# Even slots take the first half of the expert-sorted tiles, odd slots the second half

## What was changed

The sorted order of tiles stays, and so do the rows of sorted_y. What changes is which slot takes which tile. Among the 9 early slots, slot 0, 2, 4, 6, 8 take tiles 0 to 4, and slots 1, 3, 5, 7 take tiles 5 to 8. Among the 22 late slots, the first, third, ... take tiles 0 to 10, and the second, fourth, ... tiles 11 to 21. The constant that lists the slots now holds the tile of each slot, and the store to sorted_y uses the tile's row.

```diff
--- before.py
+++ after.py
@@ -47,12 +47,20 @@
         self.EARLY = self.NT - 2 * self.B
         self.NS1 = self.EARLY - self.E + 1
         self.NS2 = self.NS - self.NS1
+        Consts.ORDER = self.ORDER = [self.tile(j) for j in range(self.NS)]
         self.CAP = self.N + P
         self.ROWS = self.E * self.CAP + self.NS2 * P
         self.YROW = self.DM + 16
 
+    def tile(self, j):
+
+        if j < self.NS1:
+            return j // 2 + j % 2 * ((self.NS1 + 1) // 2)
+        return (j - self.NS1) // 2 + (j - self.NS1) % 2 * ((self.NS2 + 1) // 2)
+
 
 class Consts:
+    ORDER = []
 
 
     def __init__(self, NT, E):
@@ -85,7 +93,7 @@
             a[:, cs.FIRST:cs.FIRST + P] = -1.0 * (below.T | (row == col))
     a[:, cs.ONES:cs.ONES + P] = 1
     a[:, cs.FALL:cs.FALL + E] = E - np.arange(E)
-    a[:, cs.SLOT:cs.SLOT + cs.NS] = np.arange(cs.NS)
+    a[:, cs.SLOT:cs.SLOT + cs.NS] = cs.ORDER
     a[:, cs.REGION:cs.REGION + E] = np.arange(E) * (NT + 1) * P
     a[:, cs.LANE] = np.arange(P)
     return a
@@ -1316,6 +1324,9 @@
                 turn_x(j + 1)
             down(j)
 
+    def row(j):
+        return (sh.ORDER[j] + (NS1 if j >= NS1 else 0)) * P
+
     @block.scalar
     def _(act):
         def take_xt(j):
@@ -1375,7 +1386,7 @@
             if j + 1 < NS:
                 high_w2(j + 1, 1)
             act.wait_ge(s_ys, j + 1)
-            act.dma_start(sorted_y[j * P:(j + 1) * P, :], ys[:, j % 2]).then_inc(s_store[j % 2], 16)
+            act.dma_start(sorted_y[row(j):row(j) + P, :], ys[:, j % 2]).then_inc(s_store[j % 2], 16)
 
     @block.vector
     def _(dve):
@@ -1389,7 +1400,7 @@
 
         tok = [per_token[:, i] for i in range(9)]
         region = cst[:, cs.REGION:cs.REGION + E]
-        slot = cst[:, cs.SLOT:cs.SLOT + NS2]
+        slot = cst[:, cs.SLOT + NS1:cs.SLOT + NS]
 
         def low_w2(j, half):
             dve.wait_ge(s_w2_hi, 2 * j + half + 1)
```

## The program it belongs to

```python
x = attention(q, k, v, beta)                    # N, D = 3072, 384
expert_idx = np.argmax(xn @ en.T / tau, axis=1) # E = 8 experts
for e in range(E):
    mask = expert_idx == e
    h = np.maximum(x[mask] @ w1[e], 0.0)        # w1: 8 x 384 x 1024
    out[mask] = gate_w[mask, None] * (h @ w2[e])# w2: 8 x 1024 x 384
h = np.maximum(out @ w_in, 0.0)                 # 384 x 2048
return h * h @ w_out                            # 2048 x 384
```

## Where the time went without the edit

| | |
|---|---|
| time, median of 3 | 1152.6 us (1149.52 to 1153.92) |
| the profiled execution, its own time | 1151.17 us |
| its span | 1149.4 us |
| PE busy | 1076.5 us (94%) |
| DVE busy, ACT busy, POOL busy | 676.5 us (59%), 587.4 us (51%), 326.9 us (28%) |
| up matmuls L1286, first and last start | 433.1 us, 743.6 us |
| idle of PE before L1286, all slots | 4.4 us, of it 3.8 with no releaser that the profile shows |
| all DMA traffic | 131.21 MB |
| weight loads issued | 62, of 1536 KB each where they are made |
| DMA busy share and GB/s, slices 17 to 20 of 40 | 0.9 each; 390, 396, 388, 395 |

### One profiled run, no edit

How to read it: one execution, slowest core, us unless ns; L and a number is a source line. 1 busy time by engine, 2 the same in 40 slices (tenths; PEclk the granted TensorE clock), 3 DMA queues, 4 the chain that set the end, 5 groups by cost and what they waited for, 6 DMA issues and landing times. The chain is left out here.

```text
span 1149.4 us, 25530 instructions
## 1 busy us (share of the span) xinstructions
PE 1076.5 (94%) x10428; PEld 840.3 (73%) x10428; DVE 676.5 (59%) x1393; ACT 587.4 (51%) x1229; POOL 326.9 (28%) x296
## 2 busy tenths in 40 slices
PE   2799999999999989999999899969999999999998
PEld 1488888888888879999999899935555555555554
DVE  4588887888888736665557556734343434344333
ACT  2367776677776644545656555623332433333332
POOL 3566667767677731200002100031010000000000
PEclk9999999999999988999999999979999999999999
DMA  7022222233332049999989971031010100000000
GB/s 114 5 39 44 44 43 58 66 82 85 80 83 50 16 153 342 390 396 388 395 293 375 344 263 43 22 93 29 29 30 1 35 22 29 1 28 1 29 1 28
DMA packets 130564, 131.21 MB, mean 114 GB/s; under 512 B 78280, under 2 KB 116880, under 8 KB 130448
## 3 DMA queue, kind: packets, MB, share of 16 engines
q1 hardware_dynamic: 120448, 105.72, 29.4%
q0 software_dynamic: 5536, 17.50, 4.4%
q10 hardware_dynamic: 4464, 6.35, 1.5%
HBM read 129.90 MB, written 21.68 MB: 132 GB/s over the span
## 5 line engine op out<-in xcount | busy, mean ns | idle before, releaser
L1666 PE MATMUL mlp_ps<-xg_t,win 128*128 128x512 f16 x864 | 202.5, 382 | 1.0 <-DVE xg_t L1746 1.0
L1677 PE MATMUL mlp_ps<-wout,sq_hl 128*128 128x384 f16 x1152 | 200.9, 326 | 0.0
L1286 PE MATMUL expert_ps<-xs_t,w_sb 128*128 128x128 f32 x1488 | 174.2, 278 | 4.4 <-issue 3.8
L1286 PEld LDWEIGHTS expert_ps<-xs_t,w_sb 128*128 128x128 f32 x1488 | 172.7, 194 | 6.2 <-issue 5.2
L1677 PEld LDWEIGHTS mlp_ps<-wout,sq_hl 128*128 128x128 f16 x1152 | 112.7, 98 | 83.5
L1666 PEld LDWEIGHTS mlp_ps<-xg_t,win 128*128 128x128 f16 x864 | 85.0, 99 | 94.2 <-issue 2.8
L1753 DVE TENSOR_TENSOR sq<-relu 128x512 f32<-128x512 f32 x96 | 66.5, 692 | 138.7 <-ACT relu L1703 137.5
L1397 DVE TENSOR_TENSOR w_hl<-w_sb,w_hl 128x1536 fp32r<-128x1536 f32 x62 | 108.6, 1753 | 54.4 <-ACT w_hl L1332 54.3
L768 DVE TENSOR_TENSOR p_cur<-newt,cst 128x256 f16<-128x256 f32 x288 | 108.8, 418 | 51.7 <-PE newt L414 48.5
L1297 PE MATMUL expert_ps<-w_hl,ht_hl 128*128 128x384 f32 x744 | 137.4, 339 | 0.6 <-issue 0.6
L1703 ACT ACTIVATE relu<-mlp_ps 128x512 f32<-128x512 f32 x96 | 57.3, 597 | 147.5 <-PE mlp_ps L1666 147.5
(11 more groups left out here) (220 smaller groups left out, 1672.0 us busy)
## 6 DMA issues: line engine op xcount, KB each, us to landing
w_sb<-in_moe_w SPq DMA_DIRECT2D x62, 1536.0 KB
sorted_y<-ys ACTq DMA_DIRECT2D x31, 200.0 KB, 6.0
xs<-sorted_x SPq DMA_DIRECT2D x31, 192.0 KB, 11.6
k_raw<-in_k SPq DMA_DIRECT2D x24, 192.0 KB, 3.0
q_pad<-in_q SPq DMA_DIRECT2D x24, 192.0 KB, 3.8
v_raw<-in_v SPq DMA_DIRECT2D x24, 192.0 KB, 4.1
out<-o_sb SPq DMA_DIRECT2D x6, 768.0 KB, 3.5
sorted_x<-zeros SPq DMA_DIRECT2D x11, 384.0 KB, 5.4
```

The source lines that it names most:

```text
L1286: mm = pe.matmul(ps[:, 1 + half, c * P:(c + 1) * P], w1_sb[j % 2][:, kd, f], xs_t[:, kd], start=(kd == 0), stop=(kd == KD - 1))
L1666: mm = pe.matmul(ps[:, 4 + f % 2, :], win[:, a, kd, f * P:(f + 1) * P], xg_t[:, par, b, kd], start=(kd == 0 and a + b == 0), stop=(kd == K ...
L1677: mm = pe.matmul(ps[:, t, 0:DM], sq_hl[:, f % RING, a, t * P:(t + 1) * P], wout[:, b, f], start=(f == 0 and a + b == 0), stop=(f == K2 - 1 ...
```

## Expected

TensorE was taken to bound the expert stage at 9.88 us per slot; late waits of 1.78, 2.01 and about 1 us, 4.8 us in all, should go: 1152.6 - 4.8 = 1147.8 us, range 1145.5 to 1151.5.

## Timing with the edit

Run time went down by 0.52%.

| | before | after |
|---|---|---|
| median | 1152.31 us, 11 runs (1149.01 to 1155.4) | 1146.24 us, 11 runs (1143.81 to 1149.37) |
| profiled execution: its own time, its span | 1151.17, 1149.4 us | 1145.37, 1143.6 us |
| all DMA traffic | 131.21 MB | 106.04 MB |
| first up group starts | 433.07 us | 431.63 us |
| last up group starts (its first matmul) | 738.38 us | 731.93 us |

The ratio after to before is 0.9948, 95% interval 0.9937 to 0.996, so the change saves 6.1 us by the medians, and 4.6 to 7.3 us by the interval.

A forecast was written before the change was run, and what follows sets the result against it.

The forecast's parts named there:

- The way it named: Expert stage: TensorE bounds it at 9.88 us per slot, so removed weight loads gain only TensorE's waits for weights, 4.8 us.
- its way to a slower time: Expert stage: both walks reach new experts in neighbouring slots where dense weights load too, lengthening waits; 1155 us.
- the two long delays: Late slots: two up groups come 1.78 and 2.01 us late over 9.88 us, and these waits should go.
- about 1 us of shorter ones: Expert slots around 575 us: they lose about 1 us together waiting for weights, and this should go.
- How many reloads: Expert stage: at most 9 early and about 9 late reloads, 17 or 18 slots instead of 24, 20 MB less.
- The early wait: One early slot: 0.60 us before its down matmuls probably stays, as early experts reload nearly every slot in either order.

## Afterwards

### Why the prediction was right

The forecast was 1147.8 us from 1152.6 us, a gain of 4.8 us; measured were 1146.24 us and a gain of 6.1 us, with an interval of 4.6 to 7.3 us. The way it named is the one that was found: TensorE bounds the stage, and fewer loads are worth just the waits that end with them. It gave the larger chance, 0.74, to a change within 0.5% and 0.22 to a larger gain. Measured was 0.52%, 0.4 to 0.63% by the interval, so which side of 0.5% the gain lies on is not settled.

**The main cause.** TensorE bounds the expert stage: from the up matmuls of one slot to those of the next it takes 9.88 us. The kernel before lost 4.89 us more there, because the up matmuls of five slots (13, 14, 15, 20 and 21) waited for their weights w1, in two stretches in which GpSimd's loads of the dense weights w_in and w_out shared the DMA engines with a reload of both expert matrices in every slot. All ten slots whose loads run beside the dense ones reloaded before, and four do after. Then none waits: from the first slot's up matmuls to the last slot's it was 305.31 us before and 300.30 us after. Two runs show it from both sides. The changed order with every slot made to reload took 1152.24 us, as long as the kernel before (1152.18 us beside it). The old order with all its reloads, but with only 16 columns of each dense load (6.1 MB less), took 1146.88 us (1152.51 us beside it). The forecast had the waits and their size from the trace, but not the dense loads as the other half of their cause; it named them only in its way to a slower time.

**The sum.** The forecast added the two long delays (1.78 and 2.01 us) and about 1 us of shorter ones, read from the distances between the up matmuls of neighbouring slots. All of them went, 4.89 us. The rest of the difference between 4.9 and 6.1 us is within the interval, and within what the start of the stage varies from one execution to another (431.35 to 435.43 us in eight profiled executions). No run ties it to the change.

**Where the sizes come from.** A reloading slot moves 3.15 MB of weights, 0.20 MB of tokens and 0.20 MB of stores, 3.55 MB. With the engines at 395 GB/s that are 3.90 MB in 9.88 us; full windows of 10 us in the kernel before show 380 to 399 GB/s. With one piece of w_in, 0.52 MB, it is 4.07 MB, and 0.17 MB too much, which takes 0.43 us: the steps of slots 13 and 14 in the kernel before were 0.39 and 0.44 us over. With two pieces of w_out it is 4.60 MB, and 0.69 MB too much, 1.75 us: those of slots 19 and 20 were 1.78 and 2.01 us over. Without dense loads there is slack, so the remaining reloads are free: where no dense loads ran, slots that reloaded took 9.88 us, but for slots 1, 2, 6 and 7 in two of the kernels, 0.49 us over at most.

This is worked out after the result, and the close match is in part luck. At 388 GB/s, the mean of the windows from 614 to 654 us, the same sum gives 0.6 and 2.0 us. It also counts excess for slots that did not wait, the first three with a piece of w_in and one of the three with two of w_out: six times 0.43 us would be 2.6 us and three times 1.75 us 5.3 us, where the kernel before lost 1.05 and 3.84 us. With w_out moved, the same loads beside w_in cost 1.96 us, 1.46 of it in one slot. That the first slots are spared because loads are issued early, 14.2 us ahead for w1 of slot 20, is argued and not shown. So the sum tells in which stretches waits can arise, and only roughly how long they are. That two pieces per slot beside reloads made the two long waits is shown by a run: w_out issued later and one piece per slot took them away, for 1148.42 us.

The Trainium skill, page "DMA: Bandwidth & Descriptors", section "Where 436 GB/s comes from", puts the limit between HBM and SBUF at about 358 GB/s a core, half of the 716 GB/s that a stack gives two cores, and that of the fabric at 435. At 358 GB/s, by estimate, 3.55 MB would take 9.91 us, and every reloading slot would wait a little. Only one core was at work here, and the trace is not held to that share: full windows of the kernel before show 380 to 399 GB/s, and reloading slots without dense loads take 9.88 us. The same page, section "Queues, rings and completion order", says that a DMA engine takes turns between the queues that have work, packet by packet; that would let GpSimd's loads delay SyncE's w1. The trace agrees so far as the up matmuls of slot 20 began only 16.0 us after w1 was issued while those loads ran, where 14.2 us would have caused no delay; no run here looks at single packets.

**How many reloads.** The forecast was at most 9 reloading slots among the early ones and about 9 among the late ones, where there were 9 and 15 before. It was 7 and 9, and 25.2 MB less in place of 20. The two early ones are of no value: with the new order in the early slots alone 6.3 MB less were moved and the kernel took 1152.34 us. With it in the late slots alone, and 18.9 MB less, it took 1145.77 us. Counting bytes would have overrated the change; what counts is in which slots they are moved.

**The early wait.** The forecast said rightly that the 0.60 us that TensorE waits before the down matmuls of slot 4 would stay, but for a wrong reason, that early experts reload nearly every slot. It stayed at 0.61 us in a kernel that reloaded nothing from slot 2 on. There ScalarE waits 1.72 us for VectorE's gate arithmetic of the slot before, and 1.26 us for VectorE once more. The profile calls both kinds of wait "issue", and only the timeline of all engines tells them apart.

**The way to slower.** The forecast's way to a slower time, 1155 us, was that new experts in neighbouring slots beside dense loads make longer waits. The changed order had one such pair there, slots 12 and 13, and even with a reload in every slot the time was no longer than before, 1152.24 us. So this rival was weaker than it looked.

### What to carry to other kernels

When loads are hidden behind arithmetic, fewer bytes are worth only the waits that end with them. Work out, stage by stage, bytes per step against the measured rate times the step's length, and look for the steps where a second stream pushes the sum over. That tells where waits can come, and the trace tells how long they are. Moving that stream can give much of what a new order gives: issuing the pieces of w_out later and one per slot, by one added line, took the kernel before from 1152.51 to 1148.42 us. A wait without a named releaser isn't always a load: look at what the other engines do in that microsecond before pricing it.

### What the runs showed of the hardware that was not expected

A full DMA system did not slow TensorE: an up group (the 48 up matmuls of a slot) took 5.52 us in the kernel that reloaded in every slot, at a DMA share of 1.04 and 391 GB/s, and 5.52 us with no reloads.

A wait can be followed by a slower clock. With the new order in the early slots alone TensorE stood still for 2.27 us at 637 to 639 us, and its next up group took 7.22 us in place of 5.60. Windows of that kernel, with busy us of PE, PEld, DVE, ACT and POOL, then the granted clock, the DMA share and GB/s:

```profile
637.00:640.00 3.00, 0.73 (x7) 0.72 (x7) 2.93 (x6) 1.94 (x3) 1.72 (x4) 1.00 1.06 376
640.00:643.00 3.00, 3.00 (x18) 3.00 (x18) 1.33 (x1) 0.00 (x0) 1.17 (x3) 0.56 1.06 371
643.00:646.00 3.00, 3.00 (x25) 3.00 (x25) 0.69 (x1) 0.60 (x1) 0.00 (x0) 0.87 1.03 399
```

The granted clock was 0.56 from 640 to 643 us, near the lower of its two levels, 1.2 of 2.4 GHz, and then rose again. After the waits of 1.62 and 1.80 us of the kernel before it stayed at 1.00. So the up group took 1.6 us longer. But nearly all of that time would have been waited anyway: the slower group gave the next slot's weights time to come, and the wait of 1.80 us that the kernel before has there is gone. From slot 19's up group to slot 22's it was 33.91 us in that kernel and 33.48 us in the kernel before, 0.43 us more for the longer wait and the slower clock together. This was seen once, in one profiled execution.

An issue on SyncE can take long itself when the DMA engines are full: the issue of slot 21's w1 took 2.76 us in the kernel before, with a DMA share of 1.02 from 630 to 634 us, and 0.38 us after the change. Most issues in full windows stayed short, so a full system alone does not make one long.
